# Seven block products in place of eight for the up products of four feed-forward groups

**Profile.** One profiled execution on the slowest core, in us unless ns is written; L12 is line 12 of the kernel. 1 busy time (PEld: TensorE's weight loads), 2 busy tenths in 40 slices (PEclk: granted clock), 3 DMA queues, 4 the chain that ended last, 5 costly groups with the idle time before them and its releaser, 6 DMA issues.

```text
span 1019.2 us, 17541 instructions
## 1 busy us (share of the span) xinstructions
PE 1009.2 (99%) x5742; PEld 835.5 (82%) x5743; DVE 596.2 (58%) x1339; ACT 283.9 (28%) x491; POOL 119.5 (12%) x108
## 2 busy tenths in 40 slices
PE   8999999999999999999999999999999999999998
PEld 6898888888888888888888888887888888888886
DVE  4455432667577747774777688676644535454642
ACT  3544332221221122112211212132434333333431
POOL 5781000000000000000000000001211221111211
PEclk9999999999999999999999999999999999999999
DMA  9999600511151133104210433012753425254311
GB/s 361 377 328 327 162 1 0 119 48 42 59 107 42 42 79 88 52 32 110 66 52 22 119 130 124 22 42 73 269 192 122 163 92 170 76 186 146 120 36 38
DMA packets 56042, 118.13 MB, mean 116 GB/s; under 512 B 8997, under 2 KB 23781, under 8 KB 55472
## 3 DMA queue, kind: packets, MB, share of 16 engines
q1 hardware_dynamic: 51200, 103.40, 32.3%
q0 software_dynamic: 4480, 13.91, 4.1%
q10 hardware_dynamic: 304, 0.09, 0.0%
HBM read 100.57 MB, written 17.61 MB: 116 GB/s over the span
## 4 chain that ended last, share of the span: by engine, by line
PE 96%; DMA 2%; DVE 1%; POOL 0%; SPq 0%; issue 0%; ACT 0%; DVEq 0%; POOLq 0%
PE bank L1074 38%; PE bank L1102 19%; PE bank L1440 15%; PE bank L1464 15%; PE bank L1448 2%; DMA rows<-in_steps 2%; PE bank L594 1%; PE bank L564 1%; PE bank L673 1%; PE bank L608 1%; DVE probs L522 1%; PE bank L576 1%; POOL q_dec L460 0%; SPq L384 0%; PE bank L1139 0%
## 5 line engine op out<-in xcount | busy, mean ns | idle before, releaser
L1006 DVE SCALAR_TENSOR_TENSOR products<-y_sb,gate_row 128x512 f32<-128x512 f32 x320 | 221.0, 691 | 13.0 <-ACT y_sb L824 2.9
L1074 PE MATMUL bank<-x_hi,wab_hi 128*128 128x512 f32 x576 | 224.2, 389 | 0.2 <-issue 0.2
L1074 PE MATMUL bank<-x_hi,wab_lo 128*128 128x512 f32 x576 | 224.1, 389 | 0.0
L1074 PE MATMUL bank<-x_lo,wab_hi 128*128 128x512 f32 x576 | 224.1, 389 | 0.0
L1440 PE MATMUL bank<-w,xe 128*128 (+1 forms) x648 | 158.9, 399 | 0.2 <-issue 0.2
L1440 PEld LDWEIGHTS bank<-w,xe 128*128 128x128 f32 x648 | 119.3, 188 | 27.9 <-issue 1.5
L1020 DVE TENSOR_TENSOR g_sb<-bank,b_sb 128x512 f32<-128x512 f32 x72 | 49.7, 691 | 139.0 <-PE bank L1074 139.0
L1074 PEld LDWEIGHTS bank<-x_hi,wab_hi 128*128 128x128 f32 x576 | 108.1, 188 | 22.8 <-issue 0.4
L1074 PEld LDWEIGHTS bank<-x_hi,wab_lo 128*128 128x128 f32 x576 | 108.1, 188 | 22.5
L1074 PEld LDWEIGHTS bank<-x_lo,wab_hi 128*128 128x128 f32 x576 | 108.1, 188 | 22.4
L1102 PE MATMUL bank<-wo_hi,g_hi 128*128 128x512 f32 x288 | 112.9, 392 | 0.0
(11 more groups left out here) (179 smaller groups left out, 1063.5 us busy)
## 6 DMA issues: line engine op xcount, KB each, us to landing
raw<-in_w SPq DMA_DIRECT2D x64, 512.0 KB, 5.9
gate_row<-xT_dram SPq DMA_DIRECT2D x80, 256.0 KB, 3.2
rows<-in_steps SPq DMA_DIRECT2D x20, 768.0 KB, 7.6
rows<-in_steps SPq DMA_DIRECT2D x24, 256.0 KB, 8.4
wab_raw<-in_weights SPq DMA_DIRECT2D x24, 256.0 KB, 9.4
x_rows<-y_sb SPq DMA_DIRECT2D x6, 1024.0 KB, 8.6
xT_dram<-x_all SPq DMA_DIRECT2D x4, 1024.0 KB, 14.1
x_raw<-xT_dram SPq DMA_DIRECT2D x16, 256.0 KB, 8.2
```

The source lines that it names most:

```text
L1006: nc.vector.scalar_tensor_tensor(products, y_sb[:, t], 1.0, gate_row[e % GATE_SLOTS], ALU.mult, ALU.mult, accum_out=L3[:, t, e:e + 1]).the ...
L1074: ins = nc.tensor.matmul(to, wab(w, f, j), x[s][:, k, :], start=(k == 0 and m == 0), stop=(k == KD - 1 and m == 2))
```

**Old kernel.**

- median of 3 runs: 1022.12 us (1021.53 to 1023.52)
- span of the profiled execution: 1019.2 us
- PE busy: 1009.2 us, 99%
- weight load (PEld) busy: 835.5 us, 82%
- VectorE (DVE) busy: 596.2 us, 58%
- ScalarE (ACT) busy: 283.9 us, 28%
- GpSimd (POOL) busy: 119.5 us, 12%
- share of the chain that ended last: up products L1074 / down products L1102: 38% / 19%
- VectorE dot products of the gates, L1006: 320, 221.0 us
- load of 256 KB of up weights, issue to landing: 9.4 us
- load of 256 KB of x from DRAM, issue to landing: 8.2 us
- load of 256 KB gate row, issue to landing: 3.2 us
- granted TensorE clock, mean: 1.000

**Reference program.**

```
# attention: y, a decayed linear attention, laid out as x of 3072 tokens x 512
# first feed-forward, the part that the change touches
a = x @ w_a                      # 3072x512 @ 512x1536
b = x @ w_b
x = (a * b) @ w_out              # 1536x512
# second feed-forward: 8 experts, each token goes to one
logits = x @ w_gate              # 512x8
e_idx = argmax(logits); gate_w = softmax(logits)[e_idx]
eom = sigmoid(x @ w_output_gate)
out[mask] = gate_w * eom[:, e] * (relu(x[mask] @ w1[e]) @ w2[e])   # FE = 1024
```

**Modification.** Groups 1 and 2, and groups 3 and 4, go as pairs (a "pass"). For each f the pair needs a and b of both groups: a 2x2 block product, with the two kinds (a, b) as rows, the two groups as columns and two halves of the 512 inputs between them. Before it was eight block products of six matmuls each; now it is seven (Winograd's form): A11 B11, A12 B21, S1 T1, S2 T2, S3 T3, S4 B22, A22 T4. The sums T of x are made on VectorE once per pass, the sums S of the weights on GpSimd once for each of the 24 steps, from weights loaded again from DRAM; high parts are made on ScalarE. Partial sums in bank 0 are copied out three times per step. The first group's down products go along as before; the second group's follow in a block of twelve slices after the up products, its low parts made by GpSimd. The first group of each pair gets its gate logits over TensorE, no longer by dot products (320 become 192). The up weights are loaded and split again for group 5. Steps on the other engines are no longer in a hardware loop.

```diff
 DOTS_AT = (4, 7, 7, 3, 7, 6, 6, 6, 7, 7, 4, 0)
 LAST_DOTS_AT = (4, 8, 8, 8, 4, 5, 8, 4, 8, 7, 0, 0, 0)
 PW = KD * FE // PARTS
 W1_SPAN, W2_SPAN = 2 * KD * FE, KE * DM
+PASSES = ((1, 2), (3, 4))
+STEPS_DONE = len(PASSES) * KF
+A11, A12, A22, S1, S2, S3, S4 = range(7)
+B11, B21, T3, B22, T1, T2, T4 = range(7)
+PRODUCTS = 7
+AFTER_P1, AFTER_P2, AFTER_U2, AFTER_P7, AFTER_U4, AFTER_C12, AFTER_ALL = range(1, PRODUCTS + 1)
+SNAPS = 3
+SNAP_P1, SNAP_U2, SNAP_U4 = range(1, SNAPS + 1)
+RELOADED = 6
+RING = 4
...
@@ -422,7 +458,9 @@
         sp.wait_ge(attn_done, ROUNDS + CREDIT)
         load_wab(sp, 1)
-        sp.wait_ge(x_lo_done, READY * KD)
+        store_x(sp, 1)
+        sp.wait_ge(x_lo_done, KD)
+        stored(1)
         load_wo(sp, 1)
...
-    def in_groups(eng, group):
-        group(0, 0, True, False)
-        with eng.Fori(0, (GROUPS - 2) // 2) as i:
-            group(2 * i + 1, 1, False, False)
-            group(2 * i + 2, 0, False, False)
-        group(GROUPS - 1, 1, False, True)
+    def in_groups(eng, group, in_pass):
+        group(0, 0, 0, True)
+        for p in range(len(PASSES)):
+            in_pass(eng, p)
+        group(GROUPS - 1, 1, 1, False)
...
+    def load_ws(sp, n):
+        f = n % KF
+        for o in range(2):
+            for e in range(2):
+                sp.dma_start(ws_raw[e * D:(e + 1) * D, :, o],
+                             weights_in[e:2 * KD:2, o * D:(o + 1) * D, f * P:(f + 1) * P].rearrange("a p c -> p a c")
+                             ).then_inc(ws_in, 16)
...
+    def sp_pass(sp, p):
+        first, second = PASSES[p]
+        asked = GATE_SLOTS
+        for f in range(KF):
+            n = p * KF + f
+            if n + 2 < STEPS_DONE:
+                sp.wait_ge(ws_free, n + 2)
+                load_ws(sp, n + 2)
+            ready = min(2 * NE, GATE_SLOTS + sum(DOTS_AT[:f]) // TG)
+            load_gate_rows(sp, first - 1, range(asked, ready))
+            asked = ready
+            if n == 0:
+                store_y(sp, 0)
+        load_gate_rows(sp, first - 1, range(asked, 2 * NE))
+        sp.wait_ge(product_done, PRODUCTS * KF * (p + 1))
+        if p + 1 < len(PASSES):
+            load_xs(sp, p + 1, 0)
+            load_xs(sp, p + 1, 1)
+        else:
+            for q in range(HALVES):
+                load_wab(sp, q)
+        store_y(sp, first)
+        store_scale(sp, first - 1)
+        if p + 1 == len(PASSES):
+            sp.wait_ge(down2_done, p * TURNS + 8)
+            load_x(sp, GROUPS - 1, 1)
+        sp.wait_ge(part_done, p + 1)
+        load_gate_rows(sp, second, range(GATE_SLOTS))
+        store_y(sp, second)
+        store_scale(sp, first)
     def sp_ff(sp):
-        def group(g, s, first, last):
...
+    def xs_mix(dve, p, which):
+        for j in which:
+            if j == 0:
+                for h in range(2):
+                    dve.wait_ge(xs_in[h], 16 * TG * (p + 1))
+            else:
+                dve.wait_ge(xs_mixed, 4 * p + j)
+            to, a, b = ((T1, T3, B11), (T2, B22, T1), (T4, B21, T2), (T3, B22, T3))[j]
+            nc.vector.tensor_tensor(xs_raw[:, to], xs_raw[:, a], xs_raw[:, b], ALU.subtract).then_inc(xs_mixed, 1)
+    def xs_low(dve, p, which):
+        dve.wait_ge(xs_mixed, 4 * p + 4)
+        for v in which:
+            dve.wait_ge(xs_hi_done, PRODUCTS * p + XS_ORDER.index(v) + 1)
+            nc.vector.tensor_tensor(xs_lo[:, v], xs_raw[:, v], xs_hi[:, v].bitcast(F32), ALU.subtract).then_inc(xs_lo_done, 1)
+    def ws_set_free(eng, n):
+        if n < 2:
+            eng.wait_ge(a_done, (10, KF)[n])
+        else:
+            eng.wait_ge(product_done, PRODUCTS * (n - 1))
+    def ws_high(act, n, part):
+        to = ws_hi[n % 2]
+        if part == 0:
+            act.wait_ge(ws_in, 64 * (n + 1))
+            ws_set_free(act, n)
+            ins = nc.scalar.copy(to[:, A11:A12 + 1], ws_raw[:, 0:2])
+        elif part == 1:
+            ins = nc.scalar.copy(to[:, A22], ws_raw[:, 3])
+        else:
+            act.wait_ge(ws_mixed, 4 * (n + 1))
+            ins = nc.scalar.copy(to[:, S1:S4 + 1], ws_sum[n % 2][:, S1:S4 + 1])
+        ins.then_inc(ws_hi_done, 1)
+    def ws_rest(pool, n):
+        to, high, low = ws_sum[n % 2], ws_hi[n % 2], ws_lo[n % 2]
+        pool.wait_ge(ws_in, 64 * (n + 1))
+        ws_set_free(pool, n)
+        a11, a12, a21, a22 = (ws_raw[:, j] for j in range(4))
+        nc.gpsimd.tensor_tensor(to[:, S1], a21, a22, ALU.add).then_inc(ws_mixed, 1)
+        nc.gpsimd.tensor_tensor(to[:, S3], a11, a21, ALU.subtract).then_inc(ws_mixed, 1)
+        pool.wait_ge(ws_mixed, 4 * n + 2)
+        nc.gpsimd.tensor_tensor(to[:, S2], to[:, S1], a11, ALU.subtract).then_inc(ws_mixed, 1)
+        pool.wait_ge(ws_mixed, 4 * n + 3)
+        nc.gpsimd.tensor_tensor(to[:, S4], a12, to[:, S2], ALU.subtract).then_inc(ws_mixed, 1)
+        pool.wait_ge(ws_hi_done, 3 * n + 2)
+        nc.gpsimd.tensor_tensor(low[:, A11:A12 + 1], ws_raw[:, 0:2], high[:, A11:A12 + 1].bitcast(F32),
+                                ALU.subtract).then_inc(ws_lo_done, 1)
+        nc.gpsimd.tensor_tensor(low[:, A22], a22, high[:, A22].bitcast(F32), ALU.subtract).then_inc(ws_lo_done, 1)
+        pool.wait_ge(ws_lo_done, 3 * n + 2)
+        pool.sem_inc(ws_free, 1)
+        pool.wait_ge(ws_hi_done, 3 * n + 3)
+        nc.gpsimd.tensor_tensor(low[:, S1:S4 + 1], to[:, S1:S4 + 1], high[:, S1:S4 + 1].bitcast(F32),
+                                ALU.subtract).then_inc(ws_lo_done, 1)
+    def pool_ff(pool):
+        ws_rest(pool, 0)
+        for p in range(len(PASSES)):
+            for f in range(KF):
+                if p * KF + f + 1 < STEPS_DONE:
+                    ws_rest(pool, p * KF + f + 1)
+            for f in range(KF):
+                pool.wait_ge(g2_hi_done, p * KF + f + 1)
+                nc.gpsimd.tensor_tensor(g2_lo[:, f], g2_raw[:, f], g2_hi(f).bitcast(F32), ALU.subtract).then_inc(g2_lo_done, 1)
+    def act_pass(act, p):
+        first, second = PASSES[p]
+        def snap(n, to, after, used):
+            act.wait_ge(product_done, PRODUCTS * n + after)
+            if n > 0:
+                act.wait_ge(used, n)
+            nc.scalar.copy(to, bank[0]).then_inc(snap_read, 1)
+        def g1_high(n):
+            act.wait_ge(g1_done, n + 1)
+            if n > 1:
+                act.wait_ge(down1_done, n - 1)
+            nc.scalar.copy(g_hi[:, n % 2], g_sb[:, n % 2]).then_inc(g1_hi_done, 1)
+        def g2_high(fs):
+            for f in fs:
+                act.wait_ge(g2_done, p * KF + f + 1)
+                if f >= 2:
+                    act.wait_ge(g1_done, KF * (p + 1))
+                if f >= 2 + RING:
+                    act.wait_ge(down2_done, p * TURNS + f - RING + 1)
+                nc.scalar.copy(g2_hi(f), g2_raw[:, f]).then_inc(g2_hi_done, 1)
+        for f in range(KF):
+            n = p * KF + f
+            more = n + 1 < STEPS_DONE
+            if more:
+                ws_high(act, n + 1, 0)
+            snap(n, p1_sb, AFTER_P1, c11_done)
+            if more:
+                ws_high(act, n + 1, 1)
+            if f > 0:
+                g1_high(n - 1)
+            snap(n, u2_sb, AFTER_U2, c21_done)
+            if more:
+                ws_high(act, n + 1, 2)
+            snap(n, u4_sb, AFTER_U4, c22_done)
+            if n == 0:
+                keep_y(act, 0, down_done, KF + 2)
+            if f == DOT_SEEN:
+                act_exp(act, first - 1)
+        g2_high((0,))
+        g1_high(KF * (p + 1) - 1)
+        act_exp_og(act, first - 1)
+        g2_high((1, 2, 3))
+        keep_y(act, first, down1_done, KF * (p + 1))
+        g2_high((4, 5))
+        if p + 1 < len(PASSES):
+            for f, v in zip(range(6, 10), range(0, 8, 2)):
+                xs_high(act, p + 1, XS_ORDER[v:v + 2])
+                g2_high((f,))
+        else:
...
+        act_exp(act, first)
+        g2_high((10,))
+        if p + 1 == len(PASSES):
+            act.wait_ge(down2_done, p * TURNS + 4)
+            split_x_hi(act, 1, 1)
+        g2_high((11,))
...
-                if f == 3 and not first and not last:
-                    split_x_hi(act, g + 1, 1 - s)
                 if first and f + 2 < KF:
                     split_w_hi(act, f + 2)
-                if last and f in AT_W1_HI:
-                    split_w1(act, True, 0, AT_W1_HI[f])
+                if first and f in XS_HI_AT:
+                    act.wait_ge(a_done, f + 1)
+                    xs_high(act, 0, XS_HI_AT[f])
...
+    def dve_pass(dve, p):
+        v = nc.vector
+        first, second = PASSES[p]
+        g = first - 1
+        link, count = linker(dve, g * LINKS)
+        def g1_low(n):
+            dve.wait_ge(g1_hi_done, n + 1)
+            v.tensor_tensor(g_lo[:, n % 2], g_sb[:, n % 2], g_hi[:, n % 2].bitcast(F32), ALU.subtract).then_inc(g1_lo_done, 1)
+        for f in range(KF):
+            n = p * KF + f
+            d0 = sum(DOTS_AT[:f])
+            d1 = d0 + DOTS_AT[f]
+            cuts = [min(d0 + a, d1) for a in (3, 4, 5)]
```

(189 more changed lines are left out.)

230 lines of the change are left out of this document (146 added, 84 removed).

**Forecast.** TensorE was taken to bound the kernel: 32.4 us removed less 8 us added leaves 24.4 us, so about 997.7 us without waits; with 7 us of waits, 1004.5 us, 8 in 10 between 996 and 1017.

**After the run.** The edit cost 1.9% of the run time.

The changed kernel takes 1041.62 us (1039.91 to 1042.69, 4 runs) against 1022.13 us before: a ratio of 1.0186, 95% interval 1.0172 to 1.0201. It is slower, by 19.5 us; the forecast was 1004.5 us.

The account below looks back on a forecast made before the run.

Parts of the forecast that it names:

- the work: TensorE in 24 steps: one removed product of six matmuls saves 32.4 us; added transposes, partial products and logits cost 8 us.
- near 10 us: it fits: VectorE per 12.15 us step: six operations and up to seven dots of 0.69 us, near 10 us, so it fits.
- some 7.8 us: GpSimd per step: 2816 elements per partition at 1.42 us per 512, some 7.8 us.
- The one-buffer loop of weight loads: GpSimd's loads reuse one buffer in each step: a loop of perhaps 10 to 11 us, fitting narrowly in 12.15 us.
- the single waits: Start of the first pass, pass ends, group 5's late x load and its first steps: 7 us put on all.
- the uncovered copy at the start of each pass: At f = 0 no down product covers the last copy out of bank 0: 0.8 us, twice.
- 2 + 3.5 us: Start of the first pass: waiting for the splits of the first two weight sets, 2 + 3.5 us.
- 2 to 3 us: Ends of the passes and the late load of group 5's x: 2 to 3 us together.
- 1 to 2: Group 5's first steps: VectorE is full with the added splits, costing 1 to 2 us.
- The way to the other side: Weight loop over 13.5 us, or a copy missing its slot: every step waits over 1 us, about 1030 us; slower: 0.09.
- the copies out of bank 0: Each step: a copy with its 0.59 us eviction, matmul tail and two semaphores just fits behind one product of 1.35 us.

Follow-up runs that it names:

- the repaired version: The change plus 256-element GpSimd pieces, ScalarE's last g2 slice before group 5's x, earlier first weight highs, first-step dots behind C22, down-block weight splits, later logits: 1008.4 us.

**Why the prediction was wrong.**

The forecast was 1004.5 us with a range of 996 to 1017; the kernel took 1041.6 us, 1.9% more than before. Waits and a slower clock cost 44.8 us, where the forecast put 7 us. The largest single part, some 18 us, has one cause: VectorE's work on two SBUF tiles stood still while GpSimd worked.

**Right: the work.** That seven products in place of eight save 32.4 us of TensorE in 24 steps, and that the gate logits of two more groups give 8 us back, came to 32.7 and 7.2 us in the trace. With nothing waiting the kernel would have been 25.4 us faster.

**Wrong, and the main cause: "near 10 us: it fits" for VectorE.** The forecast counted six operations and up to seven dot products (dots) of VectorE in each step of 12.15 us, with the length of a dot taken from the trace of before, where GpSimd was idle: 0.691 us. In the change GpSimd was busy for 9.1 us in each step (93.4 us of sums and 124.8 us of low parts over 24 steps), and a VectorE operation with both inputs in SBUF that began under a GpSimd operation ended only after it. Dots took 1.024 us on average and up to 2.92 us, those without a GpSimd operation 0.681 us. Steps took 13.2 us instead of 12.24 us, 19 us in all (0.9 us of it other matmuls); the waits showed as PE waiting for VectorE's eviction of the block C22, 15.1 us over 18 times (2.6 us of it in the first step, mostly for another reason). With GpSimd's low parts cut from operations of up to 1024 elements to 256 and nothing else changed, the kernel took 1027.9 us, 13.7 us less, and PE waited for this eviction only in the first step. In the version with every other loss below repaired as well (1008.4 us), putting only the long operations back gave 1025.1 us. Moving the dots behind the eviction gave only 2 us, since the same lateness came back at another operation.

**Wrong: GpSimd's own time, "some 7.8 us" per step.** It was 9.1 us, as it also waits for VectorE; by its operations' lengths when VectorE stayed away it is 7.4 us. The one-buffer loop of weight loads that was named as the danger was not it: a load of 128 KB landed in 2.9 us, and after the start of the first pass PE waited for no weights in the change. They became the limit only with pieces of 128 elements, where GpSimd was busy for nearly all of each step and the kernel took 1043.9 us.

**Wrong in size: the single waits.** The forecast put 7 us on them, though its own terms add up to 8.5 to 10.5 us, and to 1.6 us more with the uncovered copy at the start of each pass. All that is lost outside the steps from f = 1 to 10 comes to near 27 us.
- The start of the first pass lost 3.4 us, while GpSimd ended the low parts of the first weights, and its first step 3.8 us (14.3 us against 10.5 us in the repaired version). They were priced at 2 + 3.5 us as waits for the splits of two weight sets; but the first step's main wait (2.6 us) was for dots placed ahead of an eviction, which themselves waited for ScalarE's copy of y.
- The end of the second pass was priced at 2 to 3 us for both passes' ends and the load of x: PE waited 5.8 us there, as ScalarE waited in order for group 5's x before it made the last high part of the second group's hidden slices, and then TensorE ran at 1.2 GHz for 6.8 us, 3.4 us more. With the two ScalarE operations in the other order and nothing else changed the kernel took 1037.6 us, 4.0 us less.
- Group 5 lost 5.7 us, not 1 to 2: the up weights were split a second time there, on a VectorE full of dots. With the splits moved ahead of it, on top of the shorter operations and ScalarE's other order, group 5 took 101.3 us in the profile, as before the change; but the whole kernel gained only 2.2 us by that (1020.2 against 1022.4 us), so what group 5's loss costs by itself stays open.
- Waits for transposes and logits in the first down block (2.0 us) were not priced.

Even with the blocking cut down, then, the forecast fails: with the shorter GpSimd operations alone the kernel still took 1027.9 us, and with these and ScalarE's other order 1022.4 us, level with the kernel before. It took the repairs of the start, the first step, the second split and the logits' place too to reach 1008.4 us.

**The way to the other side** was sized at over 1 us per step and near 1030 us, and near 1 us is what the steps lost. That is luck: its cause was sought in the weight loads and the copies out of bank 0, not in VectorE and GpSimd holding each other up, and it had a chance of 9%.

**Is the idea worth it?** In the change the removed product was worth only 15.8 us: with a product put back in its place in every step the kernel took 1057.4 us. With all repairs it was worth 29.3 us (1037.7 against 1008.4 us), and that version is 1.35% faster than the kernel before (ratio 0.9865, 0.9845 to 0.9885).

**What to carry to other kernels.**

Work moved to an idle GpSimd is not free for VectorE: list VectorE's operations with two SBUF inputs in the same stretch, and price each that can meet a GpSimd operation at up to the length of that one more, before saying whether a step fits. Cut GpSimd's operations, but not too finely: of the lengths tried here (up to 1024, 256 and 128 elements) the middle one was best, as each piece has a fixed cost and waits for VectorE too. When PE's share of the span was 99% before, look for what each removed matmul had been hiding: a wait of one microsecond in a repeated step counted some 20 times here, and one wait of 5.8 us cost another 3.4 us in clock.

**What the hardware showed that was not expected.**

- The blocking goes both ways and lasts for whole instructions. A GpSimd operation of 128x256 took 0.74 us alone and mostly 1.07 to 1.27 us behind a VectorE operation; one of 128x128 took 0.46 and 0.91 us. A small VectorE copy between SBUF tiles, with one input only, was hit as well (128x32 in 0.65 us, begun under a GpSimd operation, against 0.18 us).
- One input in PSUM is enough to escape: the evictions of C11 and C22 took 0.68 to 0.69 us whether GpSimd worked or not.
- GpSimd's low parts took 0.74, 1.29 and 2.40 us for 256, 512 and 1024 elements where VectorE stayed away: about 0.2 us fixed and 2.2 ns per element.
- After PE had been idle for most of 6 us the granted clock was 0.57 in the next 8 us, 6.8 us of it at 1.2 GHz. The Trainium skill ("TensorE: Matmul & The Clock Gate", "Why this matters for your kernels") warns that an idle gap between bursts of matmuls takes the clock back to its lower level; for this gap the trace agrees. In the traces of the other versions, waits of 1.0 to 2.6 us were followed by 3.4 us at 1.2 GHz in different places, and waits of 3.2 us and more by 3.4 or 6.8 us. The change's own trace has waits of 3.2, 2.6 and 2.4 us that the clock did not follow, so the length of a wait alone does not tell what it costs.
